# Attention and two MLPs in Strassen form: where the ramp weights' sums and the low parts of the splits are made

### What does this kernel compute?

```python
p_packed = sm_attn(p, k, v)              # 8 batches, 8 heads, 576 tokens, 32 packed keys
x = sm_attn(q, p_packed, p_packed)       # -> 4608 tokens x 512
g = x @ w_gate                           # 512 -> 1536
x = (g * (1.0 / (1.0 + np.exp(-g))) * (x @ w_val)) @ w_out          # 1536 -> 512
h = x @ w_in                             # 512 -> 2048
g = np.where(h >= 1, h, np.where(h <= -1, 0.0, (h + 1) ** 2 / 4))
out = g @ w_out2                         # 2048 -> 512
```

### What does the change do?

The four sums of "prep" 0 go from VectorE to GpSimd, and all steps of "prep" go to other slots (17 to 22 before; 5, 5, 6, 6, 13, 14 and 21 after). The load of these weights is issued in slot 1, not 3. The low parts of the gated MLP's Strassen operands ("cut_y") are made in slots 0, 1, 3 and 4 of a chunk, not in 0, 1 and 2; the fourth sum ("mix_y" 3) is made in slot 7 with the two before it. The first ramp tokens are loaded in round 6, and their sums, high and low parts are made one in a slot over slots 2 to 20 of the last round (before: slots 10 to 21, in stretches of one for each slot together with "prep"). The first high and low parts and the sums of `w_out` leave the head and go to slots 0 and 1 of the first round.

```diff
@@ head
-        for n in range(3):
-            put("cut_wy", MADE_Y[n])
-        put("mix_wy", 0)
@@ plan
-            at[6].append(("load_x", 0))
-            for k in range(4):
-                at[10 + k].append(("mix_x", 0, k))
-            for k in range(7):
-                at[14 + k].append(("cut_x_hi", 0, k))
-                at[15 + k].append(("cut_x_lo", 0, k))
+            for k, slot in enumerate((2, 4, 6, 8)):
+                at[slot].append(("mix_x", 0, k))
+            for k, slot in enumerate((9, 10, 12, 14, 17, 18, 20)):
+                at[slot - 1].append(("cut_x_hi", 0, k))
+                at[slot].append(("cut_x_lo", 0, k))
             at[4].append(("load_wo3", 0))
             for c in range(2):
-                at[8 + 2 * c].append(("cut_wo3", 0, c))
-        at[3].append(("load_w2", r))
-        for k, slot in enumerate((17, 18, 18, 19, 20, 21, 22)):
+                at[(13, 22)[c]].append(("cut_wo3", 0, c))
+        if r == B - 2:
+            at[18].append(("load_x", 0))
+        at[1].append(("load_w2", r))
+        for k, slot in enumerate((5, 5, 6, 6, 13, 14, 21)):
             at[slot].append(("prep", r, k))
-        at[23].append(("store_w2", r))
+        at[22].append(("store_w2", r))
         if r == 0:
             at[0][:0] = ("turn2", 0, 2), ("cut_a", 0, 1)
-            at[2].append(("load_wy_raw", 1))
+            at[0] += ("cut_wy", 0), ("cut_wy", 1)
+            at[1] += ("cut_wy", 6), ("mix_wy", 0)
+            at[3].append(("load_wy_raw", 1))
@@ after_hidden
-        if e == 4:
-            self.put("cut_y", g, 0)
         if e == 7:
             self.put("mix_y", g, 1)
             self.put("mix_y", g, 2)
-        if g and e == 0:
-            self.put("mix_y", g - 1, 3)
-        if g and e < 3:
-            for c in range(2 * e + 1, 2 * e + 3):
-                self.put("cut_y", g - 1, c)
+            self.put("mix_y", g, 3)
+        for c in ((1, 2), (3, 4), (), (5,), (6,), (), (), ())[e] if g else ():
+            self.put("cut_y", g - 1, c)
+        if e == 4 and g < NY:
+            self.put("cut_y", g, 0)
@@ ramp: after_hidden(NY * CHUNK + 3) is added behind the first product left over,
@@ and the later two calls become + 4 and + 5
@@ vector -> gpsimd
                 elif name == "prep" and args[1] == 0:
                     i, _ = args
                     s, raw = wi_mix, wi_raw
                     q.wait_ge("wi_out", 32 * i)
                     q.wait_ge("wi_in", 32 * (i + 1))
                     e.tensor_tensor(s[:, 2], raw[:, 1, 0:2], raw[:, 1, 2:4], ALU.add).then_inc(sems["mixed_w"], 1)
                     q.wait_ge("mixed_w", 4 * i + 1)
                     e.tensor_tensor(s[:, 3], s[:, 2], raw[:, 0, 0:2], ALU.subtract).then_inc(sems["mixed_w"], 1)
                     e.tensor_tensor(s[:, 4], raw[:, 0, 0:2], raw[:, 1, 0:2], ALU.subtract
                                     ).then_inc(sems["mixed_w"], 1)
                     q.wait_ge("mixed_w", 4 * i + 2)
                     e.tensor_tensor(s[:, 5], raw[:, 0, 2:4], s[:, 3], ALU.subtract).then_inc(sems["mixed_w"], 1)
```

More of the change, by code:

```diff
@@ L285, in ramp @@
                 self.multiply_y(NY - 1, 1)
+                self.after_hidden(NY * CHUNK + 3)
             self.product(q, "P6")
@@ L297, in ramp @@
             else:
-                self.after_hidden(NY * CHUNK + 2)
+                self.after_hidden(NY * CHUNK + 4)
                 self.multiply_y(NY - 1, 2)
@@ L324, in ramp @@
                 self.multiply_y(NY - 1, 6)
-                self.after_hidden(NY * CHUNK + 3)
+                self.after_hidden(NY * CHUNK + 5)
                 for n in range(1, 3):
@@ L1009, in vector @@
                                     ).then_inc(sems["a_lo"], 1)
[L1010 to L1021, removed]
                 elif name == "mix_x":
@@ L1117, in gpsimd @@
                                     ).then_inc(sems["yl"], 1)
+                elif name == "prep" and args[1] == 0:
+                    i, _ = args
+                    s, raw = wi_mix, wi_raw
+                    q.wait_ge("wi_out", 32 * i)
+                    q.wait_ge("wi_in", 32 * (i + 1))
+                    e.tensor_tensor(s[:, 2], raw[:, 1, 0:2], raw[:, 1, 2:4], ALU.add).then_inc(sems["mixed_w"], 1)
+                    q.wait_ge("mixed_w", 4 * i + 1)
+                    e.tensor_tensor(s[:, 3], s[:, 2], raw[:, 0, 0:2], ALU.subtract).then_inc(sems["mixed_w"], 1)
+                    e.tensor_tensor(s[:, 4], raw[:, 0, 0:2], raw[:, 1, 0:2], ALU.subtract
+                                    ).then_inc(sems["mixed_w"], 1)
+                    q.wait_ge("mixed_w", 4 * i + 2)
+                    e.tensor_tensor(s[:, 5], raw[:, 0, 2:4], s[:, 3], ALU.subtract).then_inc(sems["mixed_w"], 1)
                 elif name == "prep" and args[1] > 2:
```

### What did one profiled run look like?

How to read it: one execution, slowest core, us unless ns; L and a number is a source line. 1 busy time by engine, 2 the same in 40 slices (tenths; PEclk the granted TensorE clock), 3 DMA queues, 4 the chain that set the end, 5 groups by cost and what they waited for, 6 DMA issues and landing times.

```text
span 1549.0 us, 26512 instructions
## 1 busy us (share of the span) xinstructions
PE 1483.6 (96%) x10232; PEld 1328.1 (86%) x10232; DVE 849.8 (55%) x1627; ACT 784.9 (51%) x1610; POOL 752.8 (49%) x801
## 2 busy tenths in 40 slices
PE   5989989999999999999799999999999999999999
PEld 3778878888898888888798888988889888889887
DVE  4687777778677677777843352342343334234222
ACT  4644634345444444534445575465565556556454
POOL 2575664646546564575554443434343443434342
PEclk8999999999999999999999999999999999999999
DMA  9849979696896968768375254435336345424331
GB/s 336 298 164 323 320 246 294 196 329 211 284 288 220 301 202 266 222 225 291 121 265 188 95 169 150 132 111 195 120 100 220 96 143 177 143 96 164 116 119 65
DMA packets 162765, 309.76 MB, mean 200 GB/s; under 512 B 14160, under 2 KB 102224, under 8 KB 162640
## 3 DMA queue, kind: packets, MB, share of 16 engines
q0 software_dynamic: 48240, 163.34, 32.9%
q1 hardware_dynamic: 114400, 144.72, 27.6%
HBM read 263.45 MB, written 44.56 MB: 199 GB/s over the span
## 4 chain that ended last, share of the span: by engine, by line
PE 87%; DVE 7%; ACT 3%; issue 1%; DMA 1%; SPq 0%; DVEq 0%; ACTq 0%
PE bank L548 82%; PE bank L632 2%; DVE g_lo L948 2%; ACT yh L810 1%; ACT g_hi L788 1%; DVE wi_lo_raw L1018 1%; DVE wi_lo_raw L1017 1%; DVE wi_lo_raw L1021 1%; DMA wy_raw<-w_out 1%; PE bank L599 1%; PE bank L582 1%; PE bank L571 1%; ACT yl_raw L805 0%; DVE x L988 0%; PE bank L620 0%
## 5 line engine op out<-in xcount | busy, mean ns | idle before, releaser
L1149 POOL TENSOR_TENSOR g3l<-g3l_raw,g3h 128x384 fp32r<-128x384 f32 x192 | 199.1, 1037 | 431.8 <-ACT g3h L868 431.5
L1047 DVE TENSOR_TENSOR total<-bank,kept 128x384 f32<-128x384 f32 x192 | 107.0, 557 | 469.1 <-PE bank L548 243.4
L548 PE MATMUL bank<-yh,wy 128*128 128x288 f32 x1344 | 307.9, 307 | 35.8 <-DVE x L988 34.4
L1116 POOL TENSOR_TENSOR yl<-yl_raw,yh 128x576 fp32r<-128x576 f32 x168 | 255.3, 1544 | 61.3 <-ACT yh L810 61.2
L548 PEld LDWEIGHTS bank<-yh,wy 128*128 128x128 f32 x1344 | 231.7, 194 | 49.6 <-issue 48.8
L548 PE MATMUL bank<-a_hi,g_hi 128*128 128x288 f32 x768 | 235.6, 307 | 11.8 <-DVE g_lo L948 5.5
L548 PE MATMUL bank<-a_hi,g_lo 128*128 128x288 f32 x768 | 229.2, 298 | 0.0
L548 PE MATMUL bank<-a_lo,g_hi 128*128 128x288 f32 x768 | 229.2, 298 | 0.0
L548 PE MATMUL bank<-wo3h,g3l 128*128 128x512 f32 x576 | 227.8, 396 | 0.0
L548 PE MATMUL bank<-xh,wi_lo 128*128 128x384 f32 x672 | 227.3, 338 | 0.0
L548 PE MATMUL bank<-xh,wi_hi 128*128 128x384 f32 x672 | 227.3, 338 | 0.0
(11 more groups left out here) (99 smaller groups left out, 2619.6 us busy)
## 6 DMA issues: line engine op xcount, KB each, us to landing
wy<-wy_scratch POOLq DMA_DIRECT2D x147, 512.0 KB, 4.8
w_raw<-w_gate SPq DMA_DIRECT2D x48, 512.0 KB, 4.5
w_raw<-w_val SPq DMA_DIRECT2D x48, 512.0 KB, 6.1
wi_hi<-w_scratch POOLq DMA_DIRECT2D x47, 512.0 KB, 4.0
wi_lo<-w_scratch POOLq DMA_DIRECT2D x47, 512.0 KB, 4.7
wi_hi<-w_scratch POOLq DMA_DIRECT2D x47, 384.0 KB, 5.4
wi_lo<-w_scratch POOLq DMA_DIRECT2D x47, 384.0 KB, 5.8
wy_scratch<-wy SPq DMA_DIRECT2D x21, 512.0 KB, 6.6
```

What stands on the lines that cost most here:

```text
L548: done = e.matmul(out, a, b, start=first and c == 0, stop=last and c == n - 1, skip_group_check=again)
L1047: e.tensor_tensor(total[t % 2][:, :], sums[k != 1][:, 0:TT], kept[(0, 2, 1, 3)[k]][:, :], ALU.add).then_inc(sems["sum"], 1)
L1116: e.tensor_tensor(yl[c][:, :, :], y[c][:, :, :], yh[c][:, :, :].bitcast(F32), ALU.subtract).then_inc(sems["yl"], 1)
L1149: e.tensor_tensor(gl[t % GR][:, :], ramp_raw[t % GR][:, :], gh[t % GR][:, :].bitcast(F32), ALU.subtract).then_inc(sems["gl"], 1)
```

### How fast was the old version?

| what | before |
|---|---|
| median of 3 runs | 1550.35 us (1549.91 to 1552.54) |
| the profiled execution, its span | 1550.79 us, 1549.0 us |
| TensorE matmul busy | 1483.6 us (96%) |
| VectorE busy | 849.8 us (55%) |
| ScalarE busy | 784.9 us (51%) |
| GpSimd busy | 752.8 us (49%) |
| granted TensorE clock, mean | 0.982 |
| gated MLP ends, ramp alone from about | 790 us |

### What was expected?

TensorE bounds the kernel, losing time only where it stands still and where the clock is lower afterwards. Seven rounds (40 us), the last round (about 9) and the head (at most 1), together about 49, less 3, gave 1504 us, range 1494 to 1519.

### Did it help?

Run time went down by 2.8%.

The changed kernel takes 1507.82 us (median of 4 runs, 1506.52 to 1509.04), the kernel before 1550.39 us: a ratio of 0.9723, 95% interval 0.9706 to 0.974, or 42.6 us less. The profiled execution's span is 1506.5 us, against 1549.0.

A forecast was written before the change was run, and what follows sets the result against it.

The forecast's parts named there:

- A stop of 3.65 us and 2.1 us of clock in each round: Around slot 17: 3.65 us of idle TensorE in 13 us, then slower matmuls costing some 2.1 us more a round.
- The change takes these sums out of VectorE's queue: Slot 17: four "prep" 0 sums hold VectorE 5.1 us before it reads the bank TensorE wants; moving them ends the stop.
- strongest way to a slower kernel: Slot 6: GpSimd's sums late, ScalarE held, tanh late, TensorE stops a microsecond longer each round; about 1560 us, slower's chance 0.03.
- The 3 us that the prediction kept back for new waits: Taken off the gain for small new waits: ScalarE one slot behind GpSimd's sums, GpSimd's queue also issuing weight loads.
- Four sums on GpSimd at 3.6 us: Four "prep" sums on GpSimd cost about 3.6 us, at 0.90 us for a same-shape subtraction, where GpSimd has room.
- The stop and the slow stretch gone in seven rounds, 40 us: Slot 17 and after: the stop and slow matmuls vanish in seven rounds, 7 x (3.65 + 2.1) = 40 us.
- The head worth at most 1 us: Moving steps out of the head gains at most 1 us; they land on VectorE in slot 1 near its next bank read.
- About 9 us in the last round: Last round, 720 to 759 us: spreading returns about 7 of 9.5 us of idle TensorE, with 2 us of clock.

The follow-up runs named there:

- round 0 relieved as well: The changed kernel with the first w_out steps back in the head and, in round 0, the ramp weights' last three low parts in slots 8, 10, 12: 1501.41 us.

### Why was the prediction right, and where its terms were off?

The main cause of the 42.6 us: four sums of weights for the ramp stood in VectorE's queue in slot 17 of every round, where VectorE was busy for 11.66 of 13 us and GpSimd beside it (lines in the last section). In the round at 285 us they took 5.1 us, TensorE stopped for 3.6 us, and its next 4.5 us ran at a granted clock of 0.50, that is 1.2 GHz. With the sums on GpSimd and, together with the high and low parts made after them, in earlier slots, and nothing else of the change, the kernel took 1512.98 us for 1550.48 before in the same comparison, 37.5 us less; with everything else of the change and these steps as before, it took 1543.28 us. Taking the sums off VectorE with every slot as before already brought 26.2 us (1524.26 us). How much of the rest comes from the sums' new slot and how much from the new slots of the high and low parts was not separated.

- **A stop of 3.65 us and 2.1 us of clock in each round: right.** Over rounds 1 to 5 idle TensorE fell from 22.5 to 5.3 us, 3.5 us a round, and the clock, from 0.97 to 1.00, gave 11.0 us of TensorE's busy time, 2.2 us a round. The stop and the clock in the round at 285 us before (timeline, then the clock after the stop):

```profile
291.58 0.58 PE L548 MATMUL bank<-yh,wy 128*128 128x288 f32 x1 [3.61 <-DVE x L988]
```

```profile
291.50:296.00 4.50, 4.42 (x18) 4.45 (x19) 2.28 (x6) 0.00 (x0) 3.66 (x4) 0.50 0.39 117
```

  18 matmuls in 4.5 us are 0.25 us each; ahead of the stop 48 took 6.39 us, 0.133 us each. The Trainium skill, "TensorE: Matmul & The Clock Gate", section "HAM oscillation — how this bites in real kernels", describes a loop in which a wait for a DMA in each pass makes the next pass start at the low clock. The trace agrees, here for a wait on VectorE: a granted clock of 0.50 behind the stop of 3.61 us, in all 2.2 us a round.

- **"The change takes these sums out of VectorE's queue": the gain was there, the reason only half right.** The prediction took the engine to be the point. With the sums left on VectorE and only the slots changed the kernel took 1513.41 us, in the median the same as with both (1512.98 us): in slot 5 the four sums cost VectorE 0.42 us each in rounds 1 to 6, 1.55 us together, and it had that: rounds 1 to 5 took 440.28 us, for 440.09 in the changed kernel. Only in round 0, where GpSimd is busy in slot 5, the sums on VectorE took 3.6 us and the round 96.87 us, for 92.97 with both. With the engine changed and the slots left, it took 1524.26 us: GpSimd came late to the sums, ScalarE waited 2.47 us for the first pair, its tanh came late, and TensorE still stopped for 1.68 us. That is the chain that the prediction named as its strongest way to a slower kernel; it exists, but only where GpSimd is behind. In the new slot ScalarE waited for the sums in no round (in round 2 they were ready 2.3 us early). The 3 us that the prediction kept back for new waits were not needed in rounds 1 to 5.

- **Four sums on GpSimd at 3.6 us: too high.** They took 0.73 to 0.75 us each, 3.0 us together; this term stood in no sum.

- **The stop and the slow stretch gone in seven rounds, 40 us: wrong for the first round.** Round 0 takes 93.06 us, as before (92.76). Its old stop of 4.58 us is gone, but the low parts of the ramp weights, which the change put in slots 13, 14 and 21, now run on GpSimd beside VectorE's sums of `w_out` in slots 14 and 22, and two new stops of 3.08 and 2.81 us stand there. With the head as before, round 0 took 93.92 us and the kernel 1505.94 us; with these low parts moved to slots 8, 10 and 12 in round 0 as well, the round took 87.3 us and the kernel 1501.41 us. This term was about 6 us too high.

- **The head worth at most 1 us: in the profiled executions the sign was wrong.** The prediction saw that the moved sums land on VectorE in slot 1 close to its next bank read, but put their cost at nothing. The first product starts 0.6 us earlier, and then TensorE stops for 2.88 us in slot 1; at slot 5 the changed kernel is 3.2 us behind. With the head put back the same point comes at 51.42 us, for 54.31 with the change. The times do not settle it, 1505.94 us for 1507.82, with intervals that overlap: two of the six profiled executions that have these steps in the head started late and came to that point at 54.50 and 54.81 us, no earlier than the changed kernel.

- **About 9 us in the last round: too low.** The last two rounds gained 17.2 us together, where the prediction's terms give 5.75 + 9 = 14.75 us. With only the steps of "prep" moved these rounds gain 13.1 us; the ramp's first tokens and the spread low parts add 4.1 us to that, and 7.9 us where they come without it.

Round 0 and the head, about 9 us short together (6 and 3.2), were made up in part by the reserve of 3 us and the 2.5 us more of the last rounds: 1507.8 us for 1504 us. The cause of the stop was read rightly; that the time came so near is in part luck, since these errors cancel.

### What carries over to other kernels?

When an in-order queue stops the engine that bounds a kernel, first look for a slot where the same work costs less on the engine where it is: here that brought 37 us, and another engine in the old slot 26 us, since the work was late there and the stop went round by a third engine. The engine counted where the new slot was crowded too: in round 0 it was worth 3.9 us in the traces, which the medians of 1513.41 and 1512.98 us do not show. Count two-input work on VectorE by what GpSimd does in the same microseconds (0.42 us alone, 1.54 us beside it), and when work is moved, look again at every place where it lands: the first round is not like the others.

### What did the runs show of the hardware that was not expected?

- **VectorE beside GpSimd.** A sum of 128x256 f32 from SBUF into SBUF takes VectorE 0.42 us alone and about 1.54 us, start to start, in slot 17, while GpSimd makes low parts of about 1.57 us each: VectorE gets about one instruction in for each of GpSimd's. VectorE's instructions with one input from PSUM and one from SBUF kept their 0.44 to 0.46 us in both places. The Trainium skill, "SBUF — State Buffer", section "Who interferes with whom", says that a VectorE instruction with two SBUF inputs contends with a GpSimd instruction that reads SBUF, and calls the contention an exclusive lock. The traces agree, with 1.54 us for 0.42. GpSimd and VectorE in slot 17 before (timeline):

```profile
285.13 6.27 POOL L1116 TENSOR_TENSOR yl<-yl_raw,yh 128x576 fp32r<-128x576 f32 x4
...
285.50 1.54 DVE L1017 TENSOR_TENSOR wi_lo_raw<-wi_lo_raw,wi_raw 128x256 f32<-128x256 f32 x1
...
286.96 1.64 DVE L1018 TENSOR_TENSOR wi_lo_raw<-wi_raw 128x256 f32<-128x256 f32 x1
...
288.53 1.62 DVE L1021 TENSOR_TENSOR wi_lo_raw<-wi_raw,wi_lo_raw 128x256 f32<-128x256 f32 x1
```

- **A stop of half the length cost no clock.** With the sums on GpSimd in the old slot idle TensorE was still 13.0 us in five rounds, but the granted clock was 1.00 as in the changed kernel, and TensorE's busy time within 1.6 us of it: of the 18.9 us that these rounds gained, 9.4 us were clock. Behind the stop of 1.68 us (us, busy times, then the granted clock):

```profile
294.86:299.00 4.14, 4.14 (x39) 3.30 (x40) 3.47 (x8) 1.45 (x3) 4.10 (x5) 1.00 0.63 179
```

  The 4 us behind the changed kernel's stop of 2.88 us in slot 1 ran at 0.50.
- **A late landing of one load goes with a start that is 4.7 us later.** In the two profiled executions below the steps up to slot 7 are the same. Where the load of `w_out` lands at 18.93 us, VectorE's four sums of it are done at 21.58, before GpSimd starts on its low parts at 21.63; where it lands at 20.73, GpSimd starts at 21.47 together with the second sum, and three of the four take 1.7 us each, not 0.6. The landing is 1.8 us of the delay, the slower sums some 3 us. The chain of waits with the head put back:

```profile
8.44 10.49 DMA wy_raw<-w_out
...
19.68 0.69 DVE wy_raw L1002
```

  The same with round 0 relieved as well:

```profile
8.71 12.02 DMA wy_raw<-w_out
...
21.48 1.80 DVE wy_raw L1002
```

  The first gate and value product starts at 31.86 us in the one and at 36.53 in the other. Of the six profiled executions with these sums in the head, four started it at 31.80 to 32.86 (landing at 18.88 to 19.22) and two at 36.23 and 36.53 (landing at 20.43 and 20.73); the two with the sums in slot 1 at 31.16 and 30.01. Why the load lands late is open, and whether the moved head makes late starts rarer was not measured.
